# Forget factors of the first two tiles spread by TensorE, not by DMA, and a rewritten prologue order

**Profile.** One profiled execution on the slowest core, in us unless ns is written; L12 is line 12 of the kernel. 1 busy time (PEld: TensorE's weight loads), 2 busy tenths in 40 slices (PEclk: granted clock), 3 DMA queues, 4 the chain that ended last, 5 costly groups with the idle time before them and its releaser, 6 DMA issues.

```text
span 814.7 us, 16676 instructions
## 1 busy us (share of the span) xinstructions
PE 778.1 (96%) x5166; PEld 720.1 (88%) x5167; DVE 591.2 (73%) x1364; ACT 253.3 (31%) x520; POOL 429.8 (53%) x588
## 2 busy tenths in 40 slices
PE   8989889999999999999999999998999999999994
PEld 7669889899999999999999999998889998999983
DVE  5856556886887887787788678576976767677672
ACT  3234326235235335235334323454000112021330
POOL 3538766644655655545646544256300355347792
PEclk9999999999999999999999999999999999999999
DMA  9966863333333333233333400545320062516650
GB/s 181 194 136 132 203 143 60 59 60 59 68 57 71 66 63 58 61 59 67 82 59 59 88 1 2 197 116 149 109 67 21 22 216 71 148 36 185 187 149 24
DMA packets 154676, 77.02 MB, mean 95 GB/s; under 512 B 108047, under 2 KB 148495, under 8 KB 154608
## 3 DMA queue, kind: packets, MB, share of 16 engines
q1 hardware_dynamic: 142416, 50.17, 29.9%
q10 hardware_dynamic: 9120, 17.30, 7.5%
q0 software_dynamic: 3072, 8.68, 2.9%
HBM read 64.20 MB, written 13.18 MB: 95 GB/s over the span
## 4 chain that ended last, share of the span: by engine, by line
PE 42%; issue 23%; DVE 18%; POOL 10%; ACT 4%; POOLq 2%; DVEq 0%; ACTq 0%
PE bank_h L1318 11%; PE bank_o L1464 10%; PE bank_b L1376 5%; POOL expert_w L553 5%; DVE terms L958 3%; PE bank_o L1324 3%; PE bank_c L1381 2%; DVE g L890 2%; PE bank_o L1567 2%; PE bank_c L1368 2%; DVE state L1110 2%; DVE decay L1040 1%; POOL g_lo L629 1%; DVE probs L1047 1%; PE bank_h L1542 1%
## 5 line engine op out<-in xcount | busy, mean ns | idle before, releaser
L629 POOL TENSOR_TENSOR g_lo<-g,g_hi 128x128 fp32r<-128x128 f32 x333 | 183.7, 579 | 146.5 <-ACT g_hi L708 146.4
L553 POOL TENSOR_TENSOR expert_w<-raw,expert_w 128x1024 fp32r<-128x1024 f32 (+2 forms) x48 | 105.1, 2214 | 110.9 <-ACT expert_w L679 109.9
L708 ACT CAST g_hi<-g 128x384 fp32r<-128x384 f32 x128 | 66.2, 517 | 251.5 <-DVE g L890 231.3
L1464 PE MATMUL bank_o<-wout_hi,g_hi 128*128 128x320 f32 x384 | 128.8, 335 | 10.9 <-POOL g_lo L629 9.7
L1464 PE MATMUL bank_o<-wout_hi,g_lo 128*128 128x320 f32 x384 | 120.0, 312 | 0.0
L1464 PE MATMUL bank_o<-wout_lo,g_hi 128*128 128x320 f32 x384 | 119.6, 311 | 0.0
L1567 PE MATMUL bank_o<-expert_w,hT_hi 128*128 (+1 forms) x448 | 101.4, 314 | 4.7 <-DVE hT_lo L1250 2.9
L679 ACT CAST expert_w<-raw 128x1024 fp32r<-128x1024 f32 (+2 forms) x48 | 44.1, 980 | 186.3 <-PE bank_h L1546 126.5
L890 DVE TENSOR_TENSOR g<-relu 128x384 f32<-128x384 f32 x128 | 79.0, 618 | 13.4 <-ACT relu L787 10.3
L1464 PEld LDWEIGHTS bank_o<-wout_hi,g_hi 128*128 128x128 f32 x384 | 73.3, 191 | 16.6 <-POOL g_lo L629 12.3
L958 DVE SCALAR_TENSOR_TENSOR terms<-x,gate_cols 128x320 f32<-128x320 f32 x144 | 81.7, 618 | 0.0
(11 more groups left out here) (266 smaller groups left out, 1605.4 us busy)
## 6 DMA issues: line engine op xcount, KB each, us to landing
forget_bc<-forget_rows SPq DMA_DIRECT2D x48, 256.0 KB, 4.5
raw<-in_moe_w_dram ACTq DMA_DIRECT2D x12, 512.0 KB, 3.7
raw<-in_moe_w_dram ACTq DMA_DIRECT2D x12, 480.0 KB, 7.0
ex_x<-regions SPq DMA_DIRECT2D x28, 192.0 KB, 2.3
q_in<-in_q_dram SPq DMA_DIRECT2D x24, 160.0 KB, 3.2
k_in<-in_k_dram SPq DMA_DIRECT2D x24, 160.0 KB, 3.9
v_in<-in_v_dram SPq DMA_DIRECT2D x24, 160.0 KB, 4.3
o_in<-in_o_gate_dram SPq DMA_DIRECT2D x24, 160.0 KB, 4.3
```

What stands on the lines that cost most here:

```text
L553: ins = pool.tensor_tensor(lo[:, here], raw[0:rows, slot, here], hi[0:rows, here].bitcast(F32), ALU.subtract)
L629: ins = pool.tensor_tensor(g_lo[:, r, here], g[:, s, here], g_hi[:, r, here].bitcast(F32), ALU.subtract)
L708: act.copy(g_hi[:, r, :], g[:, s, :]).then_inc(ghi_ready, 1)
L1464: ins = pe.matmul(bank_o[j][:, 0:DM], part[:, r, t], w[:, f, :], start=(f == 0 and n == 0), stop=(f == NF - 1 and n == 2))
```

**Starting point.**

| what | value |
|---|---|
| time, median of 3 | 818.84 us (817.6 to 818.84) |
| profiled execution | 816.46 us, its span 814.7 us |
| PE, DVE, POOL, ACT busy | 778.1, 591.2, 429.8, 253.3 us |
| granted TensorE clock in 0 to 80 us | 1.00 |
| DMA share of 0:10, 10:20, 20:30, 30:40 us | 1.04, 0.81, 0.99, 0.93 |

**Reference program.**

```python
for t in range(S):                       # q, k, v, o_gate: (4, 8, 768, 40); i_gate, f_gate: (4, 8, 768)
    m_new = np.maximum(f_gate[:, :, t] + m, i_gate[:, :, t])
    f_stab = np.exp(f_gate[:, :, t] + m - m_new)
    i_stab = np.exp(i_gate[:, :, t] - m_new)
    m = m_new
    C = f_stab * C + i_stab * outer(v_t, k_t)
    n = f_stab * n + i_stab * k_t
    y[:, :, t] = sigmoid(o_gate_t) * (C @ q_t) / np.maximum(np.abs(n . q_t), 1.0)
x = y as (3072, 320)
x = np.maximum(x @ w_in, 0.0) ** 2 @ w_out            # w_in (320, 2048), w_out (2048, 320)
expert_idx = np.argmax(x @ w_gate, axis=1)            # 8 experts; gate_w is the softmax value of the one taken
for e in range(8):
    out[mask_e] = gate_w * (np.maximum(x_e @ w1[e], 0.0) @ w2[e])    # w1[e] (320, 1024), w2[e] (1024, 320)
```

**Patch.** The factors of tiles 0 and 1 no longer go through DRAM. TensorE multiplies a one-hot column of the identity, broadcast to 128 columns, with the 32 rows of factors, so that one head's row appears in all partitions of a PSUM bank, and VectorE scans from there. Tile 1 gets a decay tensor of its own (`decay1`), so its scan no longer waits for the use of tile 0's. The order of work in the prologue changes on every engine, the filler calls after the first one go from 27 to 8, that first one from 26 matmuls to 19, and five weight pieces instead of four are split before block 0. At the end the last slot is turned in the middle of the second product before it and has its own split tensors (`last_hi`, `last_lo`); VectorE's loop over possible further slots becomes nested conditions; GpSimd tests the slots to store in groups of 5.

```diff
...
     (x2,) = region(("x2", (P, 2, TB, ROW), F32))
+    (decay1,), end = at(x2_at, ("decay1", (P, 2, HB * P), F32))
+    assert end <= x2_at + 4 * TB * ROW
     x2T_at = top[0]
...
+        def decay_of(n):
+            return decay1 if n == 1 else decay
+        def spread_banks(n):
+            return (bank_h[0], bank_h[1]) if n == 0 else (bank_o[2], bank_o[1])
         def bank_user(b, c):
...
         NFP = len(ffn_order)
-        FIRST_PIECES, FFN_PARTS = 4, 4
-        BLOCK0_AT = (0, 1, 3, 5, 6, 8, 10, 12)
+        FIRST_PIECES, FFN_PARTS = 5, 4
+        BLOCK0_AT = (2, 3, 4, 7, 9, 12, 13)
...
                     sp.dma_start(dst, rows[b, c]).then_inc(tile_in[par], 16)
-                if not (n < 2):
+                if not (n < 4):
                     load_forget(b, c)
...
                 n = nth(b, c)
-                need(sp, decays, (n - 1) * 2)
+                if not (n < 4):
+                    sp.wait_ge(decays, (n - 1) * 2)
                 rows = forget_rows.rearrange("(b a s) (c t) -> s c b a t", a=HB, s=2, t=P)
...
             sp.dma_start(forget_rows, f_row[:, :]).then_inc(forget_stored, 16)
+            load_ffn(0)
+            load_ffn(1)
             sp.wait_ge(forget_stored, 16)
-            load_forget(0, 0)
-            load_forget(0, 1)
-            for n in range(2):
-                load_ffn(n)
+            load_forget(0, 2)
+            load_ffn(2)
             load_tile(0, 2)
-            for n in range(2, FIRST_PIECES):
-                load_ffn(n)
+            load_ffn(3)
+            load_ffn(4)
             load_tile(0, 3)
-            for n in range(FIRST_PIECES, 2 * FIRST_PIECES):
+            load_forget(0, 3)
+            for n in range(FIRST_PIECES, 8):
                 load_ffn(n)
...
             load_tile(0, 4)
-            for n in range(2 * FIRST_PIECES, NFP - 2):
-                load_ffn(n)
+            load_ffn(8)
             load_tile(0, 5)
-            for n in range(NFP - 2, NFP):
+            for n in range(9, NFP):
                 load_ffn(n)
...
                 released = pool.value_load(released_i[0:1, bass.ds(e_end, 1)], min_val=1, max_val=SLOTS + 1)
-                for s in range(EARLY, SLOTS):
-                    with pool.If(begin <= s):
-                        with pool.If(released > s + 1):
-                            store_slot(s)
+                for a in range(EARLY, SLOTS, GROUP):
+                    z = min(a + GROUP, SLOTS)
+                    with pool.If(begin < z):
+                        with pool.If(released > a + 1):
+                            for s in range(a, z):
+                                with pool.If(begin <= s):
+                                    with pool.If(released > s + 1):
+                                        store_slot(s)
...
-            start_tile(0, 0)
-            act.wait_ge(gate_pe, 1)
-            act.copy(in_fac[:, :, :].rearrange("p c n -> p (c n)"), bank_o[0][:, 0:NC * B * H]).then_inc(gate_act, 1)
-            act.copy(from_start[:, :, :].rearrange("p c n -> p (c n)"), bank_o[0][:, NC * B * H:2 * NC * B * H]).then_inc(gate_act, 1)
-            act.wait_ge(gate_pe, 2)
-            act.copy(aend_bc[:, :, :].rearrange("p n c -> p (n c)"), bank_o[1][:, 0:NC * B * H]).then_inc(gate_act, 1)
+            def gate_factors():
+                act.wait_ge(gate_pe, 1)
+                act.copy(in_fac[:, :, :].rearrange("p c n -> p (c n)"), bank_o[0][:, 0:NC * B * H]).then_inc(gate_act, 1)
+                act.copy(from_start[:, :, :].rearrange("p c n -> p (c n)"), bank_o[0][:, NC * B * H:2 * NC * B * H]).then_inc(gate_act, 1)
+                act.wait_ge(gate_pe, 2)
+                act.copy(aend_bc[:, :, :].rearrange("p n c -> p (n c)"), bank_b[:, 0:NC * B * H]).then_inc(gate_act, 1)
...
+                start_tile(0, 0)
                 open_gate(0, 0)
+                gate_factors()
                 start_tile(0, 1)
...
                 split_first(1)
+                split_first(2)
                 open_gate(0, 1)
...
                 start_tile(0, 2)
-                split_first(2)
+                split_first(3)
                 open_gate(0, 2)
                 split_xhi(0, 1)
-                split_first(3)
+                split_first(4)
                 split_xhi(0, 2)
...
-                    need(dve, kw_ready, n)
-                    if n == 1:
-                        dve.wait_ge(probs_ready, n * 2)
-                    dve.wait_ge(forget_in[c % 2], b * (32 * NC // 2) + 32 * (c // 2 + 1))
+                    if n == 2:
+                        dve.wait_ge(kw_ready, 1)
+                        dve.wait_ge(probs_ready, 2)
+                    elif not (n < 2):
+                        dve.wait_ge(kw_ready, n)
+                    if not (n < 2):
+                        dve.wait_ge(forget_in[c % 2], b * (32 * NC // 2) + 32 * (c // 2))
                     for s in range(2):
-                        dve.tensor_tensor_scan(decay[:, s, :], forget_bc[c % 2][:, s, :], ident4[:, :, :].rearrange("p h t -> p (h t)"),
+                        if n < 2:
+                            dve.wait_ge(forget_spread, n * 2 + s + 1)
+                            source = spread_banks(n)[s][:, :]
+                        else:
+                            source = forget_bc[c % 2][:, s, :]
+                        if n == 0 and s == 0:
+                            dve.wait_ge(consts, 4)
+                        dve.tensor_tensor_scan(decay_of(n)[:, s, :], source, ident4[:, :, :].rearrange("p h t -> p (h t)"),
                                                0.0, ALU.mult, ALU.add).then_inc(decays, 1)
...
                         dve.wait_ge(decays, n * 2 + s + 1)
-                        dve.tensor_tensor(probs[:, s, :], src[:, :], decay[:, s, :], ALU.mult).then_inc(probs_ready, 1)
+                        dve.tensor_tensor(probs[:, s, :], src[:, :], decay_of(n)[:, s, :], ALU.mult).then_inc(probs_ready, 1)
                 if d == 3:
...
-                for c, d in ((0, 1), (0, 2), (1, 1), (0, 3), (1, 2), (0, 4), (2, 1), (0, STEPS), (1, 3), (1, 4),
+                for c, d in ((0, 1), (1, 1), (0, 2), (2, 1), (0, 3), (1, 2), (0, 4), (1, 3), (0, STEPS), (1, 4),
                              (2, 2), (1, STEPS), (2, 3), (2, 4), (2, STEPS)):
...
-            def split_h(s):
+            def split_h(s, to_hi=hT_hi, to_lo=hT_lo):
                 four = NF2 // 2
...
                     dve.wait_ge(ex_hT, s * 2 + n + 1)
-                    hi = hT_hi[:, n * four:(n + 1) * four, :].rearrange("p c t -> p (c t)")
+                    hi = to_hi[:, n * four:(n + 1) * four, :].rearrange("p c t -> p (c t)")
                     dve.tensor_copy(hi, src[:, :]).then_inc(ex_hhi, 1)
                     dve.wait_ge(ex_hhi, s * 2 + n + 1)
-                    dve.tensor_tensor(hT_lo[:, n * four:(n + 1) * four, :].rearrange("p c t -> p (c t)"), src[:, :],
+                    dve.tensor_tensor(to_lo[:, n * four:(n + 1) * four, :].rearrange("p c t -> p (c t)"), src[:, :],
                                       hi.bitcast(F32), ALU.subtract).then_inc(ex_hsplit, 1)
...
-            def slot(s, first=False, last=False):
+            def slot(s, first=False):
                 relu_h(s)
...
                     take_turned(2, bank_o)
-                if not last:
-                    split_x(s + 1)
+                split_x(s + 1)
                 if not first:
...
                 slot(s)
-            with dve.Fori(FULL - 1, SLOTS - 1) as s:
-                with dve.If(s < last_slot):
+            def slots_from(s):
+                with dve.If(last_slot > s):
                     slot(s)
-            slot(last_slot, last=True)
+                    if s + 1 < SLOTS - 1:
+                        slots_from(s + 1)
+            slots_from(FULL - 1)
+            relu_h(last_slot)
+            dve.wait_ge(lo_split, NFP + (E - 1) * NEP + 2)
+            split_h(last_slot, last_hi, last_lo)
+            scale_y(last_slot - 1)
             scale_y(last_slot)
...
             pe.wait_ge(consts, 5)
-            keep_busy(bank_c, 26)
+            keep_busy(bank_c, 19)
             pe.wait_ge(consts, 12)
+            def spread_forget(c):
+                for s, dst in enumerate(spread_banks(c)):
+                    for a in range(HB):
+                        h = 2 * a + s
+                        ins = pe.matmul(dst[:, a * P:(a + 1) * P], ident[0:B * H, h:h + 1].to_broadcast([B * H, P]), f_row[0:B * H, c * P:(c + 1) * P],
+                                        start=True, stop=True)
+                    ins.then_inc(forget_spread, 1)
...
+            pe.wait_ge(gate_dve, 7)
+            spread_forget(0)
             mix(0, 0, 0)
+            spread_forget(1)
+            mix(0, 0, 2)
             gate_rows()
-            mix(0, 0, 2)
+            pe.wait_ge(decays, 2)
             mix(0, 1, 0)
             pe.wait_ge(gate_act, 5)
-            keep_busy(bank_o[1], 2, HB)
+            mix(0, 0, 3)
+            pe.wait_ge(decays, 4)
```

(38 more changed lines are left out.)

**Estimate beforehand.** It took the prologue up to the first feed-forward product (VectorE setting the pace once fillers leave TensorE) and the last two slots as what matters: 818.84 - 4 - 3 = 811.8 us, range 806.5 to 816.0.

**Effect.** Run time went down by 1.6%.

The changed kernel takes 805.35 us (median of 4, 805.19 to 805.78) against 818.67 us (817.6 to 818.84) before: a ratio of 0.9841, 95% interval 0.9829 to 0.9852. Over all runs of this study the executions of before lie between 816.3 and 820.14 us, and its profiled one (816.46 us) was a quick one, so the two spans, 814.7 and 804.0 us, differ by only 10.7.

What follows compares the result with a forecast made beforehand.

Steps and rivals of the forecast that it cites:

- a prologue shorter by 5.5 us: Prologue: 4.5 of 5.8 us of VectorE's waits for TensorE go; with an earlier first scan and smaller gaps, 5.5 us.
- 3 us at the end: Last two slots: turning the last slot earlier removes most of a 1.77 us wait, grouped store tests part of 1.83.
- the two terms that were to bring the gain: Prologue up to the first feed-forward product, 5.5 us, and the last two slots, 3 us.
- one piece more in the prologue: Prologue: one more piece there, with 1 MB less broadcast, softens what block 0 gives back; no size of its own.
- the term of block 0: Block 0: an earlier start finds less split by GpSimd, so some of the prologue's 5.5 us is lost, 4 us kept.
- its slower case: Prologue and block 0: TensorE idles without fillers, the clock falls, splits are late; 10 us lost against 7, 822 us; chance 0.06.

**Why the prediction was wrong.**

The prediction summed a prologue shorter by 5.5 us, 1.5 us of it given back in block 0, and 3 us at the end: 7 us less, 811.8 us. The changed kernel took 805.35 us, 13.3 us less. The direction was right by luck: the two terms that were to bring the gain brought 2.0 and 0.7 us, and the bulk came from block 0, which was booked as a loss.

**The main cause is the schedule of the weight splits in block 0.** With the new schedule alone, and all else as before, the kernel took 808.86 in place of 818.14 us, 9.3 less. With the old schedule put back into the changed kernel it took 816.16 in place of 805.35 us, 10.8 more. The prediction read the new list of steps as "one piece more in the prologue", a softening, and never asked what each of the eight old steps collided with. The trace of before had the answer: TensorE waited 7.8 us in block 0 for g_lo, the low part of its operand, which GpSimd makes. At steps 5 and 10 of the 16 GpSimd took up a split at the moment when VectorE's two scans began. The split took 5.14 and 5.06 us where the same pieces beside no scan, in the changed kernel, took 3.48 and 2.66, and the g_lo that TensorE needed stood behind it; TensorE waited 2.96 and 2.17 us. At step 0 the scans were nearly done and the split took 3.56 us, but g_lo stood behind it all the same and TensorE waited 2.66 us. In the changed kernel the waits up to block 1's first product are 1.2 us in all. Moving a single piece of the changed kernel from step 4 to step 5 brought back a split of 5.13 us and a wait of 2.98 us, and cost 2.0 us in the whole. Moved on to step 6 the same piece took 3.12 us and delayed no g_lo, but TensorE waited 1.49 us for the piece itself, and the kernel took 808.12 us. The other two places were not put back alone. How much of such a wait is the slowed split and how much the order was not tried apart; at step 5 the split is longer by 1.7 us (5.14 less 3.48), of a wait of 2.96, as an estimate.

The Trainium skill ("SBUF — State Buffer", section "Who interferes with whom") says that a VectorE instruction with two inputs in SBUF contends with a GpSimd instruction that reads SBUF, and one with at most one such input does not, outside certain modes. The traces agree: beside a split the pair of scans took 3.38 us in place of 2.33, and the new scan of tile 1, whose factors lie in PSUM, took 2.31 us beside GpSimd's work:

```profile
19.75 2.31 DVE L1071 TENSOR_TENSOR_SCAN decay<-bank_o,ident 128x512 f32<-128x512 f32 x2
...
20.76 1.43 POOL L577 TENSOR_TENSOR vw<-v_in,in_fac 128x328 f32<-128x328 f32 x2
...
23.34 2.83 DVE L1071 TENSOR_TENSOR_SCAN decay<-forget_bc,ident 128x512 f32<-128x512 f32 x2
...
23.48 7.30 POOL L566 TENSOR_TENSOR win_lo<-raw,win_hi 128x256 fp32r<-128x256 f32 x8 [0.46 <-ACT win_hi L696]
```

The third of these rows, a pair of scans with both inputs in SBUF beside a split (the fourth row), took 2.83 us.

**What the waits cost was more than the waits.** Block 0 became 9.3 us shorter, the waits in it 6.6. In the kernel before the granted clock was 0.91 in both 80 to 100 and 100 to 120 us: after the second and the third time that TensorE had stood idle for g_lo (2.96 and 2.17 us) it ran for a while at 1.2 in place of 2.4 GHz, and the nine products next in line took 2.77 and 2.51 us where 1.36 is their time otherwise, 2.6 us more in all. Together that makes 9.2 of the 9.3. After the first (2.66 us) the clock stayed at 1.00. In the changed kernel it was 1.00 in both windows.

**The step that failed is the term of block 0: 1.5 us given back, where 9.3 were won.** It assumed that an earlier start finds less split. One profile of each kernel bears this out: with the old schedule put back into the changed kernel, the first product of block 0 came 2.1 us earlier than in the kernel before and the first product of block 1 only 1.05, so that 1.0 us was given back. What the term left out is the new schedule, which it counted only as a softening.

**The prologue brought 2.0 us, not 5.5.** The first product went from 52.20 to 50.21 us, although the fillers fell from 21.5% to 3.8% of the chain (27 filler matmuls became 8; the calls that make them went from 8 to 5). The first scan started at 17.50 us, not near 16.4: the spread of tile 1 and the score products now stand ahead of the gate rows on TensorE, and VectorE's scan waits for the last copy of these. Between VectorE's waits for TensorE a new one of 2.00 us arose. And the danger that the prediction gave to its slower case came true in small: TensorE stood idle for 2.82 us before 19.89 us, the granted clock fell to 0.50 in 20 to 30 us, and the outputs of tile 0 took 3.61 us where 1.88 is their time at full clock. With fillers in these waits the first product came 0.6 to 1.0 us earlier and the whole took 802.81 us.

**The end brought 0.7 us, not 3.** With the end of before put back the kernel took 805.08 us, so the time shows no gain; in the traces the part behind the last first-layer product takes 263.3 us in place of 264.0. Turning the last slot earlier did take away TensorE's wait of 1.77 us for its split, but the scaling of the slot before moved behind that split, and TensorE then waited 1.54 us for the PSUM bank which that scaling empties. The prediction removed a wait without asking which one stands next. The grouped store tests did not bring GpSimd's last split forward by more than 0.44 us of TensorE's wait (1.83 to 1.39), because GpSimd came to it 1.23 us before ScalarE's part of it was done.

**What to carry to other kernels.**

When a list of steps for background work changes, lay each old and new step beside what the other engines do at that step; here that was worth 9 to 11 us, and the work itself did not change. Put GpSimd's long operations where VectorE does not read two operands from SBUF, and behind, not ahead of, the short operation that the bounding engine waits for, but no later than their own deadline. Before counting a removed wait as won, look for the next one behind it: a buffer, a copy that comes last, or the clock.

**What the hardware showed that was not expected.**

A split on GpSimd and a pair of scans on VectorE that start together both get longer: 2.66 to 5.06 us for the same piece, and 2.33 to 3.31 us for the scans beside it. Idle time of TensorE could cost more than itself: it stood idle for 2.82 us in the changed prologue, and the clock was 0.50 (1.2 in place of 2.4 GHz) through the 10 us from 20 to 30, which nearly doubled the time of a group of small matmuls (3.61 against 1.88 us). The length of the wait alone does not tell whether the clock falls: it fell after waits of 2.17 us and, with fillers in the prologue, of 0.45 us, and stayed at 1.00 after one of 2.66 us.
